# A fused attention and two-layer gated MLP kernel: loads reordered, one attention tile moved two units later, constants split, and rms_g applied in the rounding of x

## Chip, cores and metric

The kernel runs on one core of one Trainium2 chip. The metric is the device time of one execution in microseconds; the median of a few runs is what is compared, lower is better. TensorE runs at one of two granted clock levels, 1.2 or 2.4 GHz; the profile prints the granted clock of a stretch as a share of the higher one (0.50 and 1.00).

## What is computed

An mLSTM-like attention with exponential gates over 2 batches, 8 heads, 768 steps and 40 dimensions, then an RMS norm and two gated MLPs over 1536 rows (320 wide, 1536 hidden units):

```python
m_new = maximum(f + m, i)                      # per batch, head, step
C = exp(f + m - m_new) * C + exp(i - m_new) * outer(v, k)
n = exp(f + m - m_new) * n + exp(i - m_new) * k
y = sigmoid(o) * (C @ q) / maximum(abs(n @ q), 1.0)

x = rows(y)                                    # 1536 x 320
xn = x / sqrt(mean(x * x) + 1e-6) * rms_g
x = (silu(xn @ w_gate) * (xn @ w_val)) @ w_out      # part 0
out = (sigmoid(x @ w2_gate) * (x @ w2_val)) @ w2_out # part 1
```

## The kernel before

**Tiles.** The 768 steps are cut into six chunks of 128. Chunk c of batch b is tile t = 2c + b, so there are 12 tiles. In each tile the attention is a 128 x 128 matrix of weighted scores per head plus a product with the carried state. Tiles 0 and 1 are done before the MLP begins; tiles 2 to 11 are done between pieces of the MLP. Each tile ends with the normalised rows `y[t % 2]`, their root mean square (`ssq`, `rstd`), a turn of the rows into columns that also scales them (`turn_x`, a matmul with the diagonal matrix `by_root`), and the rounding of the result into a high and a low part (`round_x` on ScalarE, `rest_x` on VectorE), because every fp32 product of the MLP is made of fp32r products of parts.

**Units.** The MLP is cut into 79 units (`UNIT_LIST`): unit u takes one slice of 128 hidden units for one block of columns. Units 0 to 6 and 7 to 13 take the first seven slices for 256 columns each; units 14 to 18 take the other five slices for 512 columns; then come five blocks of 12 units of 512 columns. For each unit TensorE makes `gate_products(u)` and `value_products(u)` (8 matmuls each) and, one unit late, `result_products(u - 1)` (8 matmuls). In between, ScalarE takes the tanh (or silu, sigmoid), VectorE multiplies (`gate_hidden`, `value_hidden`), ScalarE rounds (`round_hidden`) and VectorE takes the rest (`rest_hidden`). `gate_products(u + 1)` waits for `gate_hidden(u)`, which frees the one gate bank of PSUM.

**Tables.** What else goes on in a unit stands in tables. `SCORE_AT` gives the unit in which TensorE makes the scores of a tile, `OWN_AT` (one unit later) where its outputs are made, summed (`combine`, `update_state`) and normalised, `TURN_AT` where its rows are turned into columns of x, `EXP_AT` (one unit before the scores) where the first half of its exponentials is taken, and `PREP_AT` the units in which the third and later slices of the first layer's weights are rounded (`round_gv`, `round_wo` on ScalarE, `rest_gv` on VectorE, `rest_wo` on GpSimd). Every engine walks the units in its own order and waits on semaphores.

**Gate rows.** The running maxima and sums of the gates are scans along a row of 32 partitions, in three parts: chunk 0, chunk 1 and chunks 2 to 5 (`PARTS`). For part 2, VectorE takes the maxima in unit 0 (`stabiliser(2)`), GpSimd makes three passes of 32 x 512 in unit 1 (`less_m(2)`, `keep_logs(2)`, L354 to L372), VectorE sums in unit 2 (`sum_logs(2)`, L702), GpSimd subtracts (`less_log(2)`, L380), VectorE and ScalarE make `weight_rows(2)`, three exponentials and `decays(2)` in unit 3, and TensorE turns all of it into columns in unit `COLS_UNIT` = 4 (`turn_gates(2)`, L996 and L1002); `take_columns(2)` copies them out. The sums are also stored to DRAM (`keep_logs(2)` of SyncE, L267), from where each tile's row is loaded broadcast over the partitions (`load_logs`, L274) and masked on GpSimd by one 128 x 1024 addition (`ban_logs`, L395).

**Loads.** SyncE issues nearly all loads from one list in program order, and stands at each of them until its wait is over. In unit 2 the list has the store of part 2's sums, then the next tile's logs, then the weights of unit 3. Weight buffers are two deep (`gv_raw`, `wo_raw`). Constants (`consts`, 137.5 KB with the identity and the causal mask `banned`) and `rms_g` broadcast over the partitions (`gain_row`) come from ScalarE's queue. GpSimd multiplies y by `gain_row` (`gain_y`, `gain_tail`, L404 and L408) ahead of `turn_x`, and ahead of the root in its own order. It also makes the second tile's spread of the gate rows (`first_spread(1)`, L388); VectorE makes the first tile's.

## Time and profile before

| | us |
|---|---|
| median of 3 runs | 507.85 |
| lowest and highest run | 506.64, 509.77 |
| the profiled execution, its own time | 504.91 |
| span of the profiled execution | 503.1 |

TensorE is busy for 93% of the span, VectorE for 47%, ScalarE for 37% and GpSimd for 17%. A share of the span is a mean over stages with different limits, so it is read by stage: which wait ends last there. The span lies 1.8 us below the execution's own time and 4.75 us below the median. A wait in the profile is given with the engine that ended it; the code of a wait for several semaphores names the one that came last.

### The profile page before, as it was taken

Reading aid. Unit: us, or ns where it says so; the run is one execution under the profiler, and the core shown is the slowest. Engines: PE = TensorE matmul, PEld = TensorE weight load, DVE = VectorE, ACT = ScalarE, POOL = GpSimd, SP = SyncE. Lnnn points to the kernel's source line nnn. Section 1 sums busy time; section 2 is a strip of 40 time slices with the busy share of each in tenths; the row PEclk is TensorE's granted clock in tenths of the full one; section 3 lists DMA queues with packets and bytes.
Section 4 is the critical chain, followed back from the end, with each engine's and each line's share of the span. In section 5 each row is a group of like instructions: output and inputs, shape, how many; then the busy total and the mean of one; then the engine's idle time right before and its main releaser. Section 6 shows DMA issues by size and latency. Waiting matters only on the chain.

```text
span 503.1 us, 7904 instructions
## 1 busy us (share of the span) xinstructions
...
## 2 busy tenths in 40 slices
...
GB/s 220 149 231 48 274 78 88 153 113 154 78 52 76 40 68 54 1 1 0 59 89 99 124 78 0 1 0 0 1 53 1 0 1 0 52 2 0 1 0 52
DMA packets 16228, 31.32 MB, mean 62 GB/s; under 512 B 1968, under 2 KB 9856, under 8 KB 16192
## 3 DMA queue, kind: packets, MB, share of 16 engines
...
## 4 chain that ended last, share of the span: by engine, by line
PE 72%; issue 13%; POOL 5%; DVE 4%; DMA 3%; ACT 2%; SPq 0%; POOLq 0%; DVEq 0%; ACTq 0%
PE gv_bank L1110 44%; PE y_bank L1161 5%; PE y_bank L1162 5%; PE y_bank L1163 5%; PE tail_bank L1170 3%; PE tail_bank L1169 3%; POOL logs L395 1%; DMA qk_sb<-qk 1%; DMA gv_raw<-wgv 1%; PE att_bank L1046 1%; PE tail_bank L1098 1%; POOL wo_split L439 1%; PE att_bank L1057 1%; POOL yg L404 1%; POOL rstd L431 1%
## 5 line engine op out<-in xcount | busy, mean ns | idle before, releaser
L1110 PE MATMUL gv_bank<-x_hi,gv_split 128*128 128x512 f32 (+1 forms) x790 | 245.4, 379 | 11.0 <-DVE hid L867 8.5
L1110 PEld LDWEIGHTS gv_bank<-x_hi,gv_split 128*128 128x128 f32 x790 | 147.1, 192 | 39.1 <-issue 9.0
L1110 PE MATMUL gv_bank<-x_lo,gv_split 128*128 128x512 f32 (+1 forms) x474 | 176.1, 374 | 0.0
L575 ACT ACTIVATE hid_hi<-hid 128x512 fp32r<-128x512 f32 (+1 forms) x79 | 47.1, 596 | 156.2 <-DVE hid L880 90.5
L1110 PEld LDWEIGHTS gv_bank<-x_lo,gv_split 128*128 128x128 f32 x474 | 91.1, 192 | 14.7
L880 DVE TENSOR_TENSOR hid<-hid,gv_bank 128x512 f32<-128x512 f32 x48 | 33.0, 687 | 131.4 <-PE gv_bank L1110 131.4
L887 DVE TENSOR_TENSOR hid_lo<-hid,hid_hi 128x512 fp32r<-128x512 f32 (+1 forms) x79 | 59.7, 756 | 46.4 <-ACT hid_hi L575 46.4
L568 ACT ACTIVATE hid<-gv_bank 128x512 f32<-128x512 f32 (+1 forms) x79 | 43.8, 555 | 96.0 <-PE gv_bank L1110 95.8
L1161 PE MATMUL y_bank<-hid_hi,wo_split 128*128 128x512 f32 (+1 forms) x158 | 59.4, 376 | 1.9 <-DVE x_lo L900 1.5
L1163 PE MATMUL y_bank<-hid_hi,wo_split 128*128 128x512 f32 (+1 forms) x158 | 59.0, 374 | 1.0 <-issue 1.0
L1162 PE MATMUL y_bank<-hid_lo,wo_split 128*128 128x512 f32 (+1 forms) x158 | 59.0, 373 | 0.0
L1161 PEld LDWEIGHTS y_bank<-hid_hi,wo_split 128*128 128x128 f32 x158 | 30.2, 191 | 7.9 <-issue 1.9
L1163 PEld LDWEIGHTS y_bank<-hid_hi,wo_split 128*128 128x128 f32 x158 | 30.3, 192 | 6.2 <-issue 1.2
L1162 PEld LDWEIGHTS y_bank<-hid_lo,wo_split 128*128 128x128 f32 x158 | 30.4, 192 | 5.1
L404 POOL TENSOR_TENSOR yg<-rows_y,gain_row 128x320 f32<-128x320 f32 x12 | 10.8, 898 | 117.9 <-DVE rows_y L824 104.5
L1169 PE MATMUL tail_bank<-hid_hi,wo_split 128*128 128x512 f32 (+1 forms) x79 | 29.5, 373 | 0.0
L1170 PE MATMUL tail_bank<-hid_lo,wo_split 128*128 128x512 f32 (+1 forms) x79 | 29.4, 372 | 0.0
L867 DVE SCALAR_TENSOR_TENSOR hid<-hid,gv_bank 128x512 f32<-128x512 f32 (+1 forms) x31 | 17.4, 560 | 23.6 <-ACT hid L568 23.4
L511 ACT ACTIVATE prob<-logs,a_col 128x128 f32<-128x128 f32 x80 | 25.3, 388 | 0.0
L395 POOL TENSOR_TENSOR logs<-logs,consts 128x1024 f32<-128x1024 f32 x10 | 23.9, 2394 | 3.3 <-DMA logs<-log_store 3.3
L850 DVE TENSOR_TENSOR gv_split<-gv_raw,gv_split 128x512 fp32r<-128x512 f32 x24 | 16.9, 703 | 15.9 <-ACT w_tail L550 15.9
L876 DVE SCALAR_TENSOR_TENSOR hid<-hid,gv_bank 128x512 f32<-128x512 f32 (+1 forms) x31 | 17.5, 565 | 13.8 <-PE gv_bank L1110 12.6
...
## 6 DMA issues: line engine op xcount, KB each, us to landing
...
qk_sb<-qk SPq DMA_DIRECT2D x24, 160.0 KB
wo_raw<-wo SPq DMA_DIRECT2D x24, 160.0 KB, 3.1
...
gate<-og SPq DMA_DIRECT2D x12, 160.0 KB, 2.3
k_sb<-k SPq DMA_DIRECT2D x10, 160.0 KB, 5.5
...
```

What stands on the lines that cost most here:

```text
L395: nc.gpsimd.tensor_tensor(logs[t % 2][:], logs[t % 2][:], banned.unsqueeze(1).broadcast_to([P, H, L]), ALU.add).then_inc(logs_banned, 1)
L511: ins = nc.scalar.activation(prob[t % 2][:, h], logs[t % 2][:, h], ACT.Exp, bias=a_col[:, t, h:h + 1])
L568: ins = nc.scalar.activation(hid[j][:, 0:size], g_ps[:, 0:size], func, scale=0.5 if tanh else 1.0)
L575: nc.scalar.activation(hid_hi[j][:, 0:size], hid[j][:, 0:size], ACT.Copy).then_inc(hi_done, 1)
L880: ins = nc.vector.tensor_tensor(h, h, v_ps[:, 0:size], ALU.mult)
L887: nc.vector.tensor_tensor(hid_lo[j][:, 0:size], hid[j][:, 0:size], hid_hi[j][:, 0:size].bitcast(F32), ALU.subtract).then_inc(lo_done, 1)
L1110: mm = pe.matmul(ps[:, 0:size], lhs, rhs, start=(i == 0), stop=(i == len(passes) - 1))
L1161: pe.matmul(out, w_hi, hi, start=first, stop=False)
L1162: pe.matmul(out, w_hi, lo, start=False, stop=False)
L1163: mm = pe.matmul(out, w_lo, hi, start=False, stop=last)
L1169: pe.matmul(out, w_end, hi, start=first, stop=False)
L1170: mm = pe.matmul(out, w_end, lo, start=False, stop=last)
```

## The change

1. **Loads.** In the list of SyncE the weights of the next unit now stand ahead of the store of part 2's sums, and a tile's loads come one unit later, in the order logs, v, k, gate, qk; the first loads are reordered. 2. **Sums of the gates.** `stabiliser(2)` moves ahead of unit 0, `less_m(2)` and `keep_logs(2)` on GpSimd ahead of unit 0, `sum_logs(2)` from unit 2 to unit 1. 3. **Tables.** Tiles 4, 5 and 6 have their scores in units 8, 11 and 13 instead of 6, 9 and 12; part 2's columns are turned in unit 5 instead of 4; some weights are prepared a unit earlier. 4. **Constants.** Only 19 columns come first, the identity and a three-column `gain_col` behind the masks, and `banned` from SyncE's list. 5. **rms_g.** GpSimd's two multiplications of a tile are gone; `turn_x` reads y itself (its last 64 columns in two matmuls), and `round_x` and `rest_x` take three pieces of 128 columns, each scaled by a column of `gain_col`. 6. **Spreads.** Both tiles' spreads of the gate rows are on VectorE, and TensorE makes the second tile's exponents before its scores. 7. **ban_logs** adds the mask in four pieces of 128 x 256.

```diff
-COLS_UNIT = 4
+COLS_UNIT = 5
-SCORE_AT = {1: 2, 3: 3, 6: 4, 9: 5, 12: 6, 15: 7, 18: 8, 21: 9, 24: 10, 27: 11}
+SCORE_AT = {1: 2, 3: 3, 8: 4, 11: 5, 13: 6, 15: 7, 18: 8, 21: 9, 24: 10, 27: 11}
-PREP_AT = dict(zip([0, 1, 2, 3, 4, 7, 9, 11, 13, 15], range(2, NF)))
+PREP_AT = dict(zip([0, 1, 2, 3, 4, 7, 9, 10, 12, 14], range(2, NF)))
...
             for u in range(0, PART1 + 1):
-                if u == 2:
-                    keep_logs(2)
-                if u in OWN_AT:
-                    t = OWN_AT[u]
-                    if t + 2 < NT:
-                        load_logs(t + 2)
                 gv, out = weight_steps(u + 1)
                 for n in gv:
                     load_gv(n)
                 for n in out:
                     load_wo(n)
...
+                if u == 2:
+                    keep_logs(2)
+                if u - 1 in OWN_AT:
+                    t = OWN_AT[u - 1]
                     if t + 2 < NT:
+                        load_logs(t + 2)
                         load_v(t + 2)
...
             def ban_logs(t):
-                nc.gpsimd.tensor_tensor(logs[t % 2][:], logs[t % 2][:], banned.unsqueeze(1).broadcast_to([P, H, L]),
-                                        ALU.add).then_inc(logs_banned, 1)
+                for h in range(0, H, 2):
+                    ins = nc.gpsimd.tensor_tensor(logs[t % 2][:, h:h + 2], logs[t % 2][:, h:h + 2],
+                                                  banned.unsqueeze(1).broadcast_to([P, 2, L]), ALU.add)
+                ins.then_inc(logs_banned, 1)
...
             def round_x(t):
                 act.wait_ge(xt_done, t + 1)
+                for m in range(3):
+                    ins = nc.scalar.activation(x_hi[:, m, bass.ts(t, P)], xt_ps(t)[:, P * m:P * m + P], ACT.Copy,
+                                               scale=gain_col[:, m:m + 1])
+                ins.then_inc(xhi_done, 1)
...
             def rest_x(t):
                 dve.wait_ge(xhi_done, t + 1)
+                for m in range(3):
+                    ins = nc.vector.scalar_tensor_tensor(
+                        out=x_lo[:, m, bass.ts(t, P)], in0=xt_ps(t)[:, P * m:P * m + P], scalar=gain_col[:, m:m + 1],
+                        in1=x_hi[:, m, bass.ts(t, P)].bitcast(F32), op0=ALU.mult, op1=ALU.subtract)
+                ins.then_inc(xlo_done, 1)
...
             def turn_x(t):
-                for m in range(3):
-                    mm = pe.matmul(xt_ps(t)[:, P * m:P * m + P], yg[:, P * m:P * m + P], by_root[:], start=True, stop=True)
+                for m in range(2):
+                    pe.matmul(xt_ps(t)[:, P * m:P * m + P], y[t % 2][:, P * m:P * m + P], by_root[:], start=True, stop=True)
+                for i in range(2):
+                    mm = pe.matmul(xt_ps(t)[R * i:R * i + R, 2 * P:3 * P], y[t % 2][:, 2 * P:DM], by_root[:], start=True,
+                                   stop=True)
```

The list of SyncE from the fourth weight slice on, before (`gv_raw` and `wo_raw` are the weights; `log_store` is the DRAM copy of the sums):

```order
L278 DMA gv_raw<-wgv 128x768
L282 DMA wo_raw<-wo 128x320
L253 DMA v_sb<-v 128x336
L262 DMA k_sb<-k 128x320
L248 DMA qk_sb<-qk 40x1024 x2
L257 DMA gate<-og 128x320
L278 DMA gv_raw<-wgv 128x768
L282 DMA wo_raw<-wo 128x320
L267 DMA log_store<-log_row 16x4x128
L274 DMA logs<-log_store 128x1024
L278 DMA gv_raw<-wgv 128x768
L282 DMA wo_raw<-wo 128x320
```

The same stretch of SyncE's list in the changed kernel:

```order
L277 DMA gv_raw<-wgv 128x768
L281 DMA wo_raw<-wo 128x320
L273 DMA logs<-log_store 128x1024
L252 DMA v_sb<-v 128x336
L261 DMA k_sb<-k 128x320
L256 DMA gate<-og 128x320
L247 DMA qk_sb<-qk 40x1024 x2
L277 DMA gv_raw<-wgv 128x768
L281 DMA wo_raw<-wo 128x320
L277 DMA gv_raw<-wgv 128x768
L281 DMA wo_raw<-wo 128x320
L266 DMA log_store<-log_row 16x4x128
```

The store of the sums stood ahead of the sixth weight slice (`gv_raw` for unit 3) and now stands behind it.

VectorE in unit 2 and at the start of unit 3, before (L824 ends the normalising of tile 2, L850 and L852 are `rest_gv(4)`, L702 is the sum of part 2, L867 is `gate_hidden(3)`):

```order
L824 SCALAR_TENSOR_TENSOR rows_y<-gate,y 128x320
L850 TENSOR_TENSOR gv_split<-gv_raw,gv_split 128x2x256
L852 TENSOR_TENSOR gv_split<-gv_raw,w_tail 128x2x128
L702 SCALAR_TENSOR_TENSOR log_row<-keep,keep_log 32x512
L867 SCALAR_TENSOR_TENSOR hid<-hid,gv_bank 128x256
```

VectorE from the end of unit 1 to `combine` of tile 2 in the changed kernel (L828 and L830 are `rest_gv(3)`, L679 is the sum of part 2, L845 is `gate_hidden(2)`):

```order
L765 TENSOR_TENSOR prob<-att_bank,prob 128x1024
L865 TENSOR_TENSOR hid_lo<-hid,hid_hi 128x256
L828 TENSOR_TENSOR gv_split<-gv_raw,gv_split 128x2x256
L830 TENSOR_TENSOR gv_split<-gv_raw,w_tail 128x2x128
L679 SCALAR_TENSOR_TENSOR log_row<-keep,keep_log 32x512
L845 SCALAR_TENSOR_TENSOR hid<-hid,gv_bank 128x256
L776 TENSOR_TENSOR inter<-att_bank,r_col 128x336
```

The sum stood between the fifth weight slice and `gate_hidden(3)`, and now stands one unit earlier, ahead of `gate_hidden(2)`.

TensorE at the end of unit 4 and in unit 5 of the changed kernel (L1075 and L1077 are `turn_x(2)`, L977 and L983 `turn_gates(2)`; before, `turn_gates(2)` stood in unit 4 behind its value products and `turn_x(2)` after it):

```order
L1150 MATMUL tail_bank<-hid_lo,wo_split 128x256
L1075 MATMUL tail_bank<-by_root,rows_y 128x128 x2
L1077 MATMUL tail_bank<-by_root,rows_y 64x128 x2
L1090 MATMUL gv_bank<-x_hi,gv_split 128x256
...
L977 MATMUL tail_bank<-consts,a_row 128x16 x4
L977 MATMUL tail_bank<-consts,w_row 128x16 x3
L977 MATMUL tail_bank<-consts,r_row 128x16 x4
```

The columns of x of tile 2 now come ahead of the columns of the gates, which share their bank: `turn_gates(2)` waits until `rest_x(2)` has read it (`BEFORE_COLS` is 3 instead of 2).

## Rows read from the trace of the kernel before

**Rows 1.** Busy time by stretch: PE, PEld, DVE, ACT, POOL us (count), PE clock, DMA share, GB/s.
```profile
26.40:124.50 98.10, 77.23 (x912) 71.66 (x913) 64.53 (x130) 44.12 (x126) 48.33 (x57) 0.86 0.46 146
50.00:73.50 23.50, 14.73 (x133) 13.68 (x133) 10.27 (x25) 6.08 (x16) 7.41 (x9) 0.50 0.56 188
...
200.00:300.00 100.00, 100.00 (x514) 82.69 (x513) 52.24 (x103) 43.69 (x89) 3.36 (x6) 1.00 0.18 57
```

**Rows 2.** Timeline of TensorE: start us, us, line, what, xcount, [idle before <- releaser].
```profile
8.51 1.89 PE L1046 MATMUL y_bank<-qk_sb 40*128 40x128 f32 x16 [2.47 <-DMA qk_sb<-qk]
26.47 0.36 PE L1110 MATMUL gv_bank<-x_hi,gv_split 128*128 128x256 f32 x1 [1.26 <-DVE x_lo L841]
50.11 0.55 PE L1110 MATMUL gv_bank<-x_hi,gv_split 128*128 128x256 f32 x1 [3.22 <-DVE hid L867]
62.09 0.57 PE L996 MATMUL tail_bank<-consts,a_row 16*128 16x16 f32 x4 [4.38 <-ACT c_gate L616]
65.48 0.41 PE L1170 MATMUL tail_bank<-hid_lo,wo_split 128*128 128x256 f32 x1
70.16 1.62 PE L1098 MATMUL tail_bank<-by_root,yg 128*128 128x128 f32 x6 [4.26 <-DVE c_col L764]
75.34 0.28 PE L1110 MATMUL gv_bank<-x_hi,gv_split 128*128 128x256 f32 x1
112.79 0.83 PE L1098 MATMUL tail_bank<-by_root,yg 128*128 128x128 f32 x6
```

**Rows 3.** Timeline of SyncE's queue in units 2 and 3: start us, us to issue, DMA.
```profile
34.26 0.42 SPq L282 DMA_DIRECT2D wo_raw<-wo  x1
49.68 0.34 SPq L267 DMA_DIRECT2D log_store<-log_row  x1
```

**Rows 4.** Timeline of ScalarE, units 0 to 3.
```profile
25.24 0.49 ACT L535 ACTIVATE x_hi<-tail_bank 128x384 fp32r<-128x384 f32 x1 [0.68 <-PE tail_bank L1098]
47.30 1.26 ACT L511 ACTIVATE prob<-logs,a_col 128x128 f32<-128x128 f32 x4
48.47 0.36 ACT L568 ACTIVATE hid<-gv_bank 128x256 f32<-128x256 f32 x1
57.33 0.63 ACT L548 ACTIVATE gv_split<-gv_raw 128x512 fp32r<-128x512 f32 x1 [6.39 <-DMA gv_raw<-wgv]
```

**Rows 5.** Timeline of VectorE: the sum of part 2, `gate_hidden` of units 4, 7, 8, two `rest_hidden`.
```profile
47.92 1.73 DVE L702 TENSOR_TENSOR_SCAN log_row<-keep,keep_log 32x512 f32<-32x512 f32 x1
62.24 0.42 DVE L867 SCALAR_TENSOR_TENSOR hid<-hid,gv_bank 128x256 f32<-128x256 f32 x1
83.21 0.42 DVE L867 SCALAR_TENSOR_TENSOR hid<-hid,gv_bank 128x256 f32<-128x256 f32 x1 [1.74 <-ACT hid L568]
91.59 0.41 DVE L867 SCALAR_TENSOR_TENSOR hid<-hid,gv_bank 128x256 f32<-128x256 f32 x1
93.01 3.00 DVE L887 TENSOR_TENSOR hid_lo<-hid,hid_hi 128x256 fp32r<-128x256 f32 x1 [0.48 <-ACT hid_hi L575]
98.14 0.42 DVE L887 TENSOR_TENSOR hid_lo<-hid,hid_hi 128x256 fp32r<-128x256 f32 x1
```

**Rows 6.** DMA issues of 0 to 25 us: issuing queue, count, KB, us to landing.
```profile
gain_row<-gains ACTq DMA_DIRECT2D x1, 160.0 KB, 6.1
consts<-const ACTq DMA_DIRECT2D x1, 137.5 KB, 2.2
```

**Rows 7.** The page's traffic line: GB/s in 40 slices of 12.6 us.
```profile
GB/s 220 149 231 48 274 78 88 153 113 154 78 52 76 40 68 54 1 1 0 59 89 99 124 78 0 1 0 0 1 53 1 0 1 0 52 2 0 1 0 52
```

**Rows 8.** Timeline of GpSimd: a row of tile 1, a 128 x 256, a `less_m`, a `ban_logs`.
```profile
22.13 1.06 POOL L404 TENSOR_TENSOR yg<-rows_y,gain_row 128x320 f32<-128x320 f32 x1 [1.65 <-PE y_bank L1098]
25.00 0.72 POOL L439 TENSOR_TENSOR wo_split<-wo_raw,wo_split 128x256 fp32r<-128x256 f32 x1
39.46 1.48 POOL L360 TENSOR_TENSOR fi_row<-fi_row,m_row 32x512 f32<-32x512 f32 x1
93.34 2.38 POOL L395 TENSOR_TENSOR logs<-logs,consts 128x1024 f32<-128x1024 f32 x1
```

More of the change, by code:

```diff
@@ L50 @@
 TANH_UNITS = ENDS[1]
[L52 removed]
+SCORE_AT = {1: 2, 3: 3, 8: 4, 11: 5, 13: 6, 15: 7, 18: 8, 21: 9, 24: 10, 27: 11}
 OWN_AT = {u + 1: t for u, t in SCORE_AT.items()}
[L54 removed]
+TURN_AT = {u + (3 if u < 14 else 2): t for u, t in SCORE_AT.items()}
 EXP_AT = {u - 1: t for u, t in SCORE_AT.items()}
 BEFORE_COLS = B + sum(u < COLS_UNIT for u in TURN_AT)
[L58 to L63 removed]
+PREP_AT = dict(zip([0, 1, 2, 3, 4, 7, 9, 10, 12, 14], range(2, NF)))
+C_TAIL, C_A, C_LOG, C_SEL = 0, 1, 2, 3
+C_IDENT = C_SEL + B * H
+C_BAN = C_IDENT + P
 C_END = C_BAN + L
@@ L196, in build @@
         cols_ps = lambda p: (tail_bank[:, 0], y_bank[:, 1], tail_bank[:, 1])[p]
-        gates_in, gates_rest, consts_in, masks_in, gains_in = (
-            sem(n) for n in ("gates_in", "gates_rest", "consts_in", "masks_in", "gains_in"))
+        gates_in, gates_rest, consts_in, ident_in, ban_in, masks_in, gains_in = (
+            sem(n) for n in ("gates_in", "gates_rest", "consts_in", "ident_in", "ban_in", "masks_in", "gains_in"))
         qk_in = [sem(f"qk_in{n}") for n in range(3)]
@@ L339, in _ @@
                         load_gate(t + 2)
+                    if t + 3 < NT:
+                        load_qk(t + 3)
             for n in range(B1 - B0):
@@ L491, in _ @@
             nc.scalar.activation(act_warm[:], half_pow[:], ACT.Exp)
-            act.dma_start(gain_row[:], gains.broadcast_to([P, DM])).then_inc(gains_in, 16)
+            act.dma_start(ident, const[:, C_IDENT:C_BAN]).then_inc(ident_in, 16)
+            act.dma_start(gain_col[:], gains).then_inc(gains_in, 16)
             def first_masks():
@@ L527, in turn_root @@
             def turn_root(t):
+                if t == 0:
+                    act.wait_ge(ident_in, 16)
                 act.wait_ge(rstd_done, t + 1)
@@ L918, in _ @@
             first_spread(0, 1)
+            first_spread(1, 0)
+            first_spread(1, 1)
             weight_rows(0)
+            early_weigh(0, 0)
+            early_weigh(0, 1)
             stabiliser(1)
-            for t in range(B):
-                early_weigh(t, 0)
-                early_weigh(t, 1)
+            early_weigh(1, 0)
+            early_weigh(1, 1)
             normalise(0)
@@ L930, in _ @@
             weight_rows(1)
+            stabiliser(2)
             rest_x(1)
@@ L995, in turn_gates @@
                     for c in range(c0, end):
-                        mm = pe.transpose(cols_ps(p)[:, at:at + B * H], row[0:B * H, c, :], consts[0:B * H, 0:B * H])
+                        mm = pe.transpose(cols_ps(p)[:, at:at + B * H], row[0:B * H, c, :], ident[0:B * H, 0:B * H])
                         at += B * H
@@ L1184, in _ @@
             own_outputs(1, 1).then_inc(att_out, 1)
+            pe.wait_ge(ident_in, 16)
             turn_gates(0)
@@ L1263, in gate_value @@
         return w.reshape(2, 3, P, NF, P).transpose(3, 2, 0, 1, 4)
+    gain = weights["moe_rms_g"]
     data = {
@@ L1267 @@
         "fi_in": np.tile(np.stack([f_gate.reshape(B * H, CH, L), i_gate.reshape(B * H, CH, L)], axis=1), (2, 1, 1, 1)),
-        "gains": weights["moe_rms_g"].reshape(1, DM),
+        "gains": np.concatenate([gain, gain[2 * P:DM]]).reshape(3, P).T,
         "const": constants(), "masks": mask_factors(),
```

86 lines of the change are left out of this document (23 added, 63 removed).

## The prediction

> **What bounds the kernel now.** I read the busy time by stretch first. From 200 to 300 us TensorE is busy for 100.00 of 100 us, and so it goes on to the end, so nothing on another engine counts there. From 26.4 to 124.5 us, which is units 0 to 14, it is busy for 77.23 of 98.10 us at a granted clock of 0.86, and from 50 to 73.5 us for 14.73 of 23.50 us at 0.50, the lower level of 1.2 GHz [rows 1]. The time to be won lies in the first 125 us, and most of it around 50 to 73 us.
>
> Next the timeline of TensorE with the waits. The reader is to see four places [rows 2]: 2.47 us for the first q and k, gate products of unit 4 at 50.11 after 3.22 us for `gate_hidden`, the turn of part 2's gate rows at 62.09 after 4.38 us, and `turn_x(2)` at 70.16 after 4.26 us for the copies of those columns. The gate products of unit 6 start at 75.34.
>
> What stands behind them is read on the other engines. SyncE issues the weights of output slice 4 at 34.26 and then stands at the store of part 2's sums until 49.68, ahead of the next weights [rows 3]. So ScalarE waits 6.39 us and rounds them at 57.33 [rows 4]. The store waits for the sum on VectorE, at 47.92 for 1.73 us [rows 5], which stands in unit 2 and also delays `gate_hidden(3)` there.
>
> **Part by part.** I follow the start of the gate products on TensorE.
>
> *Start.* `rms_g` now takes 1.5 instead of 160 KB, and 64 of 137.5 KB of constants (the mask) go behind [rows 6]: some 222 KB fewer ahead of q and k. At 220 GB/s, the rate of the first slice, that is 1.0 us, and at 274, the highest of the first five, 0.8 [rows 7]. If the two queues don't hinder each other, nothing is won. I take 0.9, nearer to the rates. In the tail of this stage the multiplication of 1.06 us on GpSimd goes, which stands ahead of tile 1's root [rows 8]. Against it, `round_x` in three pieces costs more: four 128 x 128 exponentials take 1.26 us [rows 4], so three pieces some 0.97 against 0.49 us [rows 4]; `rest_x` in pieces I put at 0.2 us more, from 0 to 0.5 by the same ratio. The sum is -0.9 - 1.06 + 0.48 + 0.2 = -1.3 us, which I round to -1.2: gate products of unit 0 at 25.3 instead of 26.47 [rows 2]. The spreads moved from GpSimd cost VectorE two more operations, beside TensorE's scores, so nothing; without this cover 1.4 us.
>
> The Trainium skill has in "DMA: Bandwidth & Descriptors", section "Issuing engines are not separate DMA queues", that DMAs of all engines run on the same 16 DMA engines and interleave. By it the 0.9 us are won; without it the start gains 0.3 us. The landing of q and k will tell, and no row here does.
>
> *Units 0 to 3.* With the sum gone from unit 2, `gate_hidden(3)` waits for its tanh, which starts at 48.47 and takes 0.36, behind 1.26 us of exponentials [rows 4], instead of for the sum's end at 49.65: -1.1 us. With the start, unit 4's gate products come at 47.8 instead of 50.11 [rows 2]. The wait there stays, since ScalarE's chain is last. The sum itself now adds up to 1.73 us to VectorE in unit 1; there TensorE has the outputs of tile 2 and a unit's products to do, and the maxima (moved ahead of unit 0, into a wait for `round_x(1)`) make room. Without that cover it costs 1.7 us. On GpSimd three passes like the one of 1.48 us [rows 8], 4.4 us in all, now stand ahead of `rest_wo(2)` and of `weigh_v(2)`, for which TensorE's state sums of tile 2 wait. GpSimd had idle time there, waiting for ScalarE's rounding, and TensorE is busy with a unit of its own. That cover is thin: 0 to +4.4 us, and I take 0.
>
> *Units 3 and 4.* The weights of unit 3 go out when their buffer is free, near 38 us, so the 6.39 us wait [rows 4] is gone. What follows it on ScalarE and VectorE (rounding, `weight_rows(2)`, three exponentials) is the same, so `gate_hidden(4)` moves from 62.24 [rows 5] by 6.39 and 1.1 us to 54.7. TensorE by then has done value products and results, and `turn_x(2)` no longer waits for the gate columns: unit 5's gate products start near 56.3.
>
> *What is late next.* Unit 4 holds the outputs of tile 3, a weight slice and now `round_x(2)`. From `gate_hidden(7)` at 83.21 to `gate_hidden(8)` at 91.59, a unit with outputs and weights, it is 8.4 us before [rows 5]. So `rest_x(2)` ends near 54.7 + 8.1 = 62.8, and `turn_gates(2)` in unit 5 waits for it. TensorE is through with the 16 products of unit 5 some 2 us after their start, at 58.3: a wait of 4.5 us is left of the two of 4.38 and 4.26 us. From 62.09 to 65.89 TensorE turned the gates and made results, 3.8 us at the lower clock [rows 2]; I take 3.5 here. Unit 6's gate products start at 66.3 instead of 75.34: -9.0 us.
>
> *From unit 6 on.* Up to unit 17 TensorE does the same work as before: four tiles' scores, outputs and turns. Two units with outputs and weights of 8.4 us are left among the short ones (9 and 12; the second with 1.26 us of exponentials in its chain), where three tiles were; tile 6 now falls into a unit of 512 columns, where TensorE has more of its own. I take -0.5 us, from +2 (a full wait more) to -3 (two of three waits gone).
>
> *ban_logs in four.* A 128 x 256 operation of GpSimd takes 0.72 us [rows 8], four 2.9 instead of 2.38 us: 0.5 us a tile on an engine with slack (48.33 of 98.10 us [rows 1]). For it a `rest_hidden` no longer takes 3.00 instead of 0.42 us [rows 5] beside a mask of 2.38 us [rows 8]. TensorE had scores to do there, so I count 0, from -1.5 to +0.5.
>
> *turn_x in four matmuls.* Three take 0.83 us in six passes [rows 2]; two more passes are at most 0.28 us. For six tiles in the full part, 0 to +1.6 us; a narrow pass hides better, and I take +0.4. The pieces of `round_x` lie there under a full TensorE [rows 1] and cost nothing; without that cover, 0.5 us a tile.
>
> The Trainium skill in "VectorE: DVE Perf Modes", section "The TRN2 errata", gives ScalarE a fixed 172 cycles beside its elements from PSUM; its figures make three pieces an estimated 0.29 us dearer than one. The trace's 0.48 us has weighed more here; by the page the start would be 0.2 us better.
>
> Sum: -9.0 - 0.5 + 0.4 = -9.1 us. The profiled execution took 504.91, so 495.8; it lies 2.94 us below the median of 507.85, so the median to expect is 498.8.
>
> **Rivals.** *The wait moves on.* For it: TensorE's turn of the gates now stands behind `rest_x(2)`, and unit 12 has outputs, weights and exponentials together. If GpSimd's passes delay tile 2 by 2 us and units 9 and 12 cost 1.5 us more each, 4 to 5 us are left: 503.8. Against it: these chains were there before.
>
> *The clock comes back.* From 50 to 73.5 us TensorE was at 0.50 [rows 1]; its 14.73 us there would be 7.4 at the higher level. I have kept half of that. If the shorter waits keep the clock up and `rest_x(2)` is early by 2 us, 4 to 5 us more are won: 494. Against it: a wait of over 3 us is still there in units 3 and 5.
>
> *Slower: the clock stays low.* One mechanism, in units 4 to 14: before, the low clock ended only after TensorE had run without a break from 70.16 on [rows 2]. Of 77.23 busy us in 15 units some 7.4 were due to the low clock [rows 1], which leaves 4.7 us a unit, or 52 for eleven; at 0.50 it would be 103. By my count they take from 47.8 to 115, 67 us. So the full price is +36 us; half of it gives 517. It decides once the low clock covers a quarter more of that stretch than I count, 9.1 of 36. For it: waits now come every three units. Against it: before had more of them and 0.86 over the whole stage [rows 1]. The Trainium skill, "TensorE: Matmul & The Clock Gate", section "HAM oscillation", says that idle gaps throttle the array again; the 0.50 behind the waits agrees.
>
> *It doesn't do what it says.* The weights are now behind no store, but if their buffer comes free late (VectorE's `rest_gv(3)` delayed by the sum), ScalarE waits again: 6 us are given back, 504.8.
>
> **How the numbers follow.** Forecast 0.60 (496 to 502), wait moves on 0.18, clock comes back 0.14, slower 0.04, not what it says 0.04. The bound that a measurement can tell is 1%, here 5.1 us: 502.8 and 512.9. Faster takes the forecast, the clock and a sixth of the first rival: 0.77. Same takes the rest of it and the last: 0.19. Slower 0.04. The range from 493 to 505.5 leaves out the slow rival, some of the edges of the first two, and ends that would need all bounds on one side.
>
> **What would show it.** Right: no wait for weights on ScalarE near 50 us; the store on SyncE near 41; unit 4's gate products at 47 to 49 us, unit 6's at 64 to 68; a wait of 3 to 6 us ahead of the gates' turn, ended by `rest_x`; `rest_hidden` under 1.2 us beside the mask. Wrong: unit 6's gate products behind 71 us, a new wait for `vw` or for a DMA, or 0.50 beyond 80 us.

## The result and the profile after

| | before | after |
|---|---|---|
| median of 4 runs each, on one chip | 507.25 | 501.94 |
| lowest and highest run | 506.37, 509.77 | 501.72, 502.43 |
| the profiled execution, its own time | 504.91 | 501.87 |
| its span | 503.1 | 499.7 |
| ratio, 95% interval | | 0.9893 (0.9857 to 0.9928) |

The change wins 5.3 us. The forecast was 498.8, so 3.1 us of what it counted on are missing. The two profiled executions lie 3.0 us apart, 3.4 in span; the stages below add up to that. Ratios and intervals, here and below, leave out executions more than 1.5% above the fastest of their kernel; medians take all.

Busy time by stretch of the changed kernel, with the columns of [rows 1], and two stretches at the lower clock:

```profile
25.00:37.00 12.00, 9.75 (x64) 8.96 (x63) 7.34 (x12) 6.36 (x18) 11.22 (x15) 0.50 0.81 239
26.40:124.50 98.10, 81.36 (x901) 74.05 (x900) 60.16 (x129) 46.82 (x139) 42.15 (x63) 0.88 0.44 136
50.00:73.50 23.50, 16.30 (x180) 15.31 (x181) 12.44 (x35) 7.66 (x23) 5.89 (x9) 0.85 0.52 154
92.00:98.00 6.00, 6.00 (x36) 5.55 (x36) 4.10 (x6) 3.94 (x13) 5.23 (x8) 0.50 0.61 213
200.00:300.00 100.00, 100.00 (x515) 82.23 (x514) 52.76 (x107) 47.29 (x97) 1.10 (x2) 1.00 0.17 57
```

From 50 to 73.5 us the clock is 0.85 instead of 0.50. Yet the stage of units 0 to 14 as a whole is at 0.88 instead of 0.86: the lower level is now mainly from 25 to 37 us and from 92 to 98 us.

Timeline of TensorE of the changed kernel, columns as in [rows 2] (L1024 scores, L1090 gate and value products, L977 turn of the gate rows, L1075 and L1077 `turn_x`):

```profile
6.55 1.16 PE L1024 MATMUL y_bank<-qk_sb 40*128 40x128 f32 x16
21.26 0.35 PE L1090 MATMUL gv_bank<-x_hi,gv_split 128*128 128x256 f32 x1 [1.98 <-DVE x_lo L819]
30.27 2.08 PE L1024 MATMUL att_bank<-qk_sb 40*128 40x128 f32 x16 [1.83 <-issue]
47.93 0.35 PE L1090 MATMUL gv_bank<-x_hi,gv_split 128*128 128x256 f32 x1 [2.12 <-DVE hid L845]
62.33 0.58 PE L977 MATMUL tail_bank<-consts,a_row 16*128 16x16 f32 x4 [5.27 <-issue]
65.94 0.41 PE L1090 MATMUL gv_bank<-x_hi,gv_split 128*128 128x256 f32 x1
72.59 0.36 PE L1090 MATMUL gv_bank<-x_hi,gv_split 128*128 128x256 f32 x1 [1.94 <-issue]
90.44 0.35 PE L1090 MATMUL gv_bank<-x_hi,gv_split 128*128 128x256 f32 x1 [2.35 <-DVE hid L845]
225.39 0.60 PE L1075 MATMUL tail_bank<-by_root,rows_y 128*128 128x128 f32 x4
225.92 0.44 PE L1077 MATMUL tail_bank<-by_root,rows_y 128*64 128x128 f32 x4
226.29 0.50 PE L1090 MATMUL gv_bank<-x_hi,gv_split 128*128 128x512 f32 x1
```

The gate products of units 0, 4 and 6 are at 21.26, 47.93 and 65.94; before they were at 26.47, 50.11 and 75.34 [rows 2]. SyncE, ScalarE and VectorE from unit 3 on show why the stretch from unit 4 to unit 6 is 7.2 us shorter (the last row of VectorE, `rest_hidden`, and that of GpSimd, the mask beside it, are for E4):

```profile
37.40 0.33 SPq L277 DMA_DIRECT2D gv_raw<-wgv  x1
37.99 0.33 SPq L281 DMA_DIRECT2D wo_raw<-wo  x1
39.06 0.34 SPq L266 DMA_DIRECT2D log_store<-log_row  x1
```
```profile
48.71 0.62 ACT L525 ACTIVATE gv_split<-gv_raw 128x512 fp32r<-128x512 f32 x1
60.47 0.86 ACT L512 ACTIVATE x_hi<-tail_bank,gain_col 128x128 fp32r<-128x128 f32 x3
```
```profile
53.30 0.42 DVE L845 SCALAR_TENSOR_TENSOR hid<-hid,gv_bank 128x256 f32<-128x256 f32 x1
61.36 0.87 DVE L819 SCALAR_TENSOR_TENSOR x_lo<-tail_bank,gain_col,x_hi 128x128 fp32r<-128x128 f32 x3 [0.27 <-ACT x_hi L512]
80.82 1.74 DVE L865 TENSOR_TENSOR hid_lo<-hid,hid_hi 128x256 fp32r<-128x256 f32 x1
```
```profile
79.45 2.82 POOL L386 TENSOR_TENSOR logs<-logs,consts 128x256 f32<-128x256 f32 x4
```

The weights are issued at 37.40, ahead of the store, and ScalarE rounds them at 48.71 without a wait; before it waited 6.39 us [rows 4]. `gate_hidden(4)` comes at 53.30 instead of 62.24 [rows 5], and `rest_x(2)` ends at 62.23, just ahead of the gates' turn at 62.33.

### The profile page after: what moved, and what is told of

It is laid out like the page before. It is cut to its first block, busy times and chain, and to the rows that moved or that the text cites. A ratio compares the mean times of both kernels' runs of the same rounds, so it can differ in the third digit from the quotient of the medians.

```text
span 499.7 us, 7997 instructions
## 1 busy us (share of the span) xinstructions
PE 471.7 (94%) x3101; PEld 389.4 (78%) x3103; DVE 232.4 (47%) x452; ACT 190.5 (38%) x433; POOL 73.0 (15%) x116
## 4 chain that ended last, share of the span: by engine, by line
PE 76%; issue 9%; DVE 6%; ACT 4%; POOL 3%; DMA 2%; DVEq 0%; ACTq 0%; POOLq 0%
PE gv_bank L1090 47%; PE y_bank L1141 6%; PE y_bank L1143 6%; PE y_bank L1142 6%; PE tail_bank L1149 3%; PE tail_bank L1150 3%; POOL logs L386 2%; PE att_bank L1035 2%; PE att_bank L1024 1%; ACT prob L483 1%; PE att_bank L1048 1%; DMA logs<-log_store 1%; DMA log_store<-log_row 1%; PE tail_bank L1075 1%; PE att_bank L1061 1%
## 5 line engine op out<-in xcount | busy, mean ns | idle before, releaser
L1090 PE MATMUL gv_bank<-x_hi,gv_split 128*128 128x512 f32 (+1 forms) x790 | 246.7, 381 | 11.6 <-DVE hid L845 7.7
L1090 PEld LDWEIGHTS gv_bank<-x_hi,gv_split 128*128 128x128 f32 x790 | 148.1, 193 | 41.6 <-issue 11.9
L1090 PE MATMUL gv_bank<-x_lo,gv_split 128*128 128x512 f32 (+1 forms) x474 | 176.8, 375 | 0.0
L1090 PEld LDWEIGHTS gv_bank<-x_lo,gv_split 128*128 128x128 f32 x474 | 91.7, 193 | 14.7
L865 DVE TENSOR_TENSOR hid_lo<-hid,hid_hi 128x512 fp32r<-128x512 f32 (+1 forms) x79 | 54.3, 687 | 46.4 <-ACT hid_hi L552 46.4
L386 POOL TENSOR_TENSOR logs<-logs,consts 128x256 f32<-128x256 f32 x40 | 28.9, 752 | 4.4 <-DMA logs<-log_store 4.4
L845 DVE SCALAR_TENSOR_TENSOR hid<-hid,gv_bank 128x512 f32<-128x512 f32 (+1 forms) x31 | 17.4, 561 | 23.5 <-ACT hid L545 23.4
L410 POOL TENSOR_TENSOR rstd<-ssq,half_pow 128x1 f32<-128x1 f32 x12 | 6.8, 568 | 115.8 <-ACT squares L496 115.8
L828 DVE TENSOR_TENSOR gv_split<-gv_raw,gv_split 128x512 fp32r<-128x512 f32 x24 | 17.7, 739 | 12.2 <-ACT w_tail L527 12.2
```

Source lines behind the costliest of these rows:

```text
L386: ins = nc.gpsimd.tensor_tensor(logs[t % 2][:, h:h + 2], logs[t % 2][:, h:h + 2], banned.unsqueeze(1).broadcast_to([P, 2, L]), ALU.add)
L865: nc.vector.tensor_tensor(hid_lo[j][:, 0:size], hid[j][:, 0:size], hid_hi[j][:, 0:size].bitcast(F32), ALU.subtract).then_inc(lo_done, 1)
L1090: mm = pe.matmul(ps[:, 0:size], lhs, rhs, start=(i == 0), stop=(i == len(passes) - 1))
```

## The experiments

Twelve kernels ran, the first eight in two groups of four and the last four together, each group on one chip beside the kernel before. Two facts hold for all. First, one kernel's executions differ: the changed kernel itself took 498.67 to 507.72 us in 12 runs of the last group (E9), 498.67 to 505.17 in the eight that its ratio uses, and the intervals of the ratios are 0.3 to 0.5% to either side, some 1.5 to 2.7 us. So a difference of 1 or 2 us is read from stages of the profiles, not from the medians. Second, the kernel before took 509.16, 509.72 and 508.27 us in the three groups, not 507.25, so an expectation in us, counted from 501.9, is compared with the ratio times 507.25, the column "scaled". The table gives, from the timeline of TensorE, the start of unit 0's gate products and the time between the starts of later ones.

| kernel | ratio (95%) | scaled | unit 0 | 0 to 2 | 2 to 4 | 4 to 6 | 6 to 18 | 7 to 18 | 18 to 30 |
|---|---|---|---|---|---|---|---|---|---|
| before | 1 | 507.25 | 26.47 | 9.86 | 13.78 | 25.23 | 69.78 | 63.55 | 84.53 |
| after, first profile | 0.9893 (0.9857 to 0.9928) | 501.8 | 21.26 | 14.59 | 12.08 | 18.01 | 74.99 | 68.34 | 85.36 |
| E9 after again | 0.9897 (0.9852 to 0.9943) | 502.0 | 24.25 | 15.12 | 11.83 | 18.07 | 74.86 | 68.37 | 85.35 |
| E1 old places | 0.9928 (0.9891 to 0.9965) | 503.6 | 24.51 | 12.91 | 12.30 | 20.45 | 73.29 | 66.23 | 85.36 |
| E3 sum in unit 2 | 0.9915 (0.9884 to 0.9945) | 502.9 | 24.32 | 10.41 | 14.57 | 19.02 | 75.28 | 68.31 | 85.42 |
| E4 mask in one | 0.9933 (0.9901 to 0.9965) | 503.9 | 21.68 | 15.03 | 11.94 | 17.93 | 75.01 | 68.41 | 85.42 |
| E5 constants whole | 0.9895 (0.9845 to 0.9946) | 501.9 | 24.55 | 16.15 | 11.92 | 18.07 | 74.93 | 68.38 | 85.38 |
| E6 rms_g on GpSimd | 0.9817 (0.9765 to 0.9869) | 498.0 | 25.83 | 15.26 | 11.71 | 17.39 | 72.25 | 66.62 | 84.53 |
| E7 fill ahead of unit 0 | 0.9883 (0.9838 to 0.9927) | 501.3 | 24.50 | 12.94 | 12.42 | 18.29 | 72.93 | 65.67 | 85.36 |
| E8 fill in three waits | 0.9842 (0.9789 to 0.9894) | 499.2 | 25.39 | 13.86 | 12.54 | 19.49 | 71.44 | 65.66 | 85.36 |
| E10 three turns | 0.9877 (0.9824 to 0.9930) | 501.0 | 26.80 | 13.01 | 12.90 | 18.30 | 71.86 | 65.00 | 84.43 |
| E11 three turns, filled | 0.9766 (0.9722 to 0.9809) | 495.4 | 21.03 | 11.17 | 16.35 | 17.34 | 71.68 | 65.00 | 84.44 |
| E12 rms_g on GpSimd, filled | 0.9750 (0.9710 to 0.9790) | 494.6 | 23.50 | 12.87 | 12.43 | 16.77 | 69.62 | 64.08 | 84.53 |

From unit 18 on every kernel has the same tiles behind it. Between units 6 and 18 the loss against before is 5.2 and 5.1 us in the two profiles of the changed kernel; that is the question of most runs.

**E1 and E2, the places of the tiles.**

```diff
-COLS_UNIT = 5
+COLS_UNIT = 4
-SCORE_AT = {1: 2, 3: 3, 8: 4, 11: 5, 13: 6, 15: 7, 18: 8, 21: 9, 24: 10, 27: 11}
+SCORE_AT = {1: 2, 3: 3, 6: 4, 9: 5, 12: 6, 15: 7, 18: 8, 21: 9, 24: 10, 27: 11}
```

E1 has both edits, with the matching turns and weights of before; E2 has the first alone. The title speaks of one tile, but three are moved: tiles 4 and 5 by two units, tile 6 by one.

> The changed kernel with the tables of before: scores of tiles 4, 5, 6 in units 6, 9, 12, the columns of part 2 in unit 4, weights prepared as before. Theory (the late places of the tiles give back what the loads win): the kernel is no slower than the changed one, 498 to 502 us, and the gain at the start of unit 15's gate products (6.8 us against before) is kept better. Rival (the late places win by themselves, and the loss behind unit 6 is the low clock's): 503 to 506 us, 1 to 4 us slower than the changed kernel.

> The changed kernel with the columns of part 2 turned in unit 4, ahead of the turn of tile 2, the new places kept. Theory (the 5.27 us wait for rest_x of tile 2 ahead of the gates' turn costs real time): the wait is gone or under 2 us, gate products of unit 6 come 2 to 4 us before 65.94, and the end is 500 to 501.5 us. Rival (another wait, for the exponentials of the gates, takes its place): gate products of unit 6 within 1 us of 65.94 and the end within 0.7 us of 501.9.

E1 took 504.33 us beside 509.16 of before, and E2 505.75 (0.9941, 0.9907 to 0.9974, scaled 504.3). Neither is faster than the changed kernel. E1 takes 20.45 us from unit 4 to 6 (the gates' turn stands in unit 4 there, and a wait of 3.61 us ahead of `turn_x(2)`) against 18.01, and 73.29 from 6 to 18 against 74.99, together 93.7 against 93.0. So the late places don't give the gain back: the theory fails. With the old places E1 is still 3.5 us slower than before from unit 6 to 18, so most of the loss lies elsewhere. The clock differs (0.58 in E1 and 0.87 after from unit 4 to 6), so these stages don't give the price of the places. The rival's 1 to 4 us are there in the ratio (1.6 to 1.8), but the intervals overlap and the stages show 0.7. In E2 the 5.27 us wait went, and one of 7.34 us stood ahead of `turn_x(2)` in the profiled execution, of 511.64 us, from which only the order of the waits is read: the rival's side, since the wait only changes its place.

**E3, the sums back in units 0 to 2.**

```diff
-                if u == 1:
+                if u == 2:
                     sum_logs(2)
...
-            less_m(2)
-            keep_logs(2)
```

The three passes on GpSimd stand in unit 1 again and the maxima in unit 0.

> The changed kernel with the maxima, GpSimd's three passes and the sum of part 2 back in units 0, 1 and 2; the order of the loads stays new. Theory (the order of the loads alone takes the 6.39 us wait away, the sum's move is worth its 1 to 2 us in unit 2): ScalarE has no wait for weights near 50 us, unit 4's gate products come 1 to 2 us later than 47.93, and the end is 502 to 503.5 us. Rival (the sum's move is what matters, by the chain from the sum to the gates' columns): the end is 505 us or more.

It took 504.8 us beside 509.16, scaled 502.9, in the theory's range. SyncE, then ScalarE, around unit 3 of E3:

```profile
39.59 0.33 SPq L281 DMA_DIRECT2D wo_raw<-wo  x1
48.87 0.34 SPq L266 DMA_DIRECT2D log_store<-log_row  x1
```
```profile
50.04 0.61 ACT L526 ACTIVATE gv_split<-gv_raw 128x512 fp32r<-128x512 f32 x1
```

The store waits for the sum until 48.87, as before [rows 3], but the weights went out ahead of it and ScalarE waits for nothing. So the new order of the loads takes the 6.39 us away without the sum's early place; no run puts the old order back. The sum's early place saves 2.5 us from unit 2 to 4 and 1.0 from 4 to 6 against the first profile (2.2 and 0.7 by E7), but costs 2.5 us from unit 0 to 2, against E7 at a like clock (12.94 us at 0.87 against 10.41 at 0.84). From unit 0 to 6 it is 44.0 us in E3, 43.7 in E7 and 44.7 and 45.0 in the changed kernel: as a whole the move of the sums wins nothing that shows. The theory's 1 to 2 us up to unit 4 fail: from unit 0 to 4 E3 is the shorter one. The scores of tile 2, first in E7 and then in E3:

```profile
32.82 1.16 PE L1024 MATMUL att_bank<-qk_sb 40*128 40x128 f32 x16 [2.98 <-issue]
```
```profile
31.62 1.16 PE L1025 MATMUL att_bank<-qk_sb 40*128 40x128 f32 x16 [1.00 <-issue]
```

Some 2.0 of the 2.5 us are this wait. VectorE and then GpSimd of E7 show where it comes from:

```profile
29.64 1.43 DVE L828 TENSOR_TENSOR gv_split<-gv_raw,gv_split 128x512 fp32r<-128x512 f32 x1 [0.25 <-ACT w_tail L527]
30.99 1.48 DVE L830 TENSOR_TENSOR gv_split<-gv_raw,w_tail 128x256 fp32r<-128x256 f32 x1
32.40 0.32 DVE L809 COPY state<-att_bank 104x168 f32<-104x168 f32 x1
```
```profile
29.07 1.45 POOL L357 TENSOR_TENSOR fi_row<-fi_row,m_row 32x512 f32<-32x512 f32 x1
30.48 1.70 POOL L366 TENSOR_TENSOR keep_log<-fi_row,m_row 32x512 f32<-32x512 f32 x1
```

The same two operations in E3, where GpSimd stood idle until 30.54 and then had two short operations of `rest_wo`:

```profile
30.13 0.69 DVE L829 TENSOR_TENSOR gv_split<-gv_raw,gv_split 128x512 fp32r<-128x512 f32 x1 [0.49 <-ACT w_tail L528]
30.74 0.54 DVE L831 TENSOR_TENSOR gv_split<-gv_raw,w_tail 128x256 fp32r<-128x256 f32 x1
```

Each of VectorE's operations in E7 ends 0.5 and 0.3 us after a pass of GpSimd has ended (30.52 and 32.18). Together they take 1.7 us longer, and the copy of the state, for which the scores of tile 2 wait, comes late by that. The Trainium skill has in "SBUF — State Buffer", section "SBUF: two separate sides", that VectorE with two SBUF inputs and a GpSimd operation that reads SBUF share a pair of ports, and that the one that starts second is blocked for the whole instruction of the other. These rows agree within 0.3 us: blocked until 30.52 and 32.18 and then as long as in E3, the two would end at 31.21 and 32.72; they end at 31.07 and 32.47.

**E4, the mask in one piece.** `ban_logs` as before, one 128 x 1024.

> The changed kernel with the mask added in one piece of 128 x 1024. Theory (a slowed rest_hidden lies beside TensorE's scores): rest_hidden takes 2.3 to 3.0 us again beside the mask, and the end is within 0.7 us of 501.9. Rival (it is on the path of the short units): 503 to 504.5 us.

505.4 us beside 509.16. The scaled time is 2 us above the changed kernel's, with intervals that overlap; but all stages from unit 4 on are within 0.1 us of it, and `rest_hidden` beside the mask took 1.30 us at the most, not 2.3 to 3.0. So the form of the mask makes no difference that the stages show, and the 3.00 us of [rows 5] did not come back with it. The mask on GpSimd and `rest_hidden` on VectorE in E4:

```profile
80.05 2.40 POOL L385 TENSOR_TENSOR logs<-logs,consts 128x1024 f32<-128x1024 f32 x1
```
```profile
81.42 1.30 DVE L863 TENSOR_TENSOR hid_lo<-hid,hid_hi 128x256 fp32r<-128x256 f32 x1
```

`rest_hidden` ends 0.27 us behind the mask here, at 82.72, and 0.29 us behind the mask in four in the changed kernel, at 82.56; in all nine such places of up to 256 columns in before, the changed kernel and E4 it ends 0.27 to 0.29 us behind it. The four pieces don't let VectorE in between. How long `rest_hidden` takes follows from how much of the mask is left when it starts.

**E5, the constants whole.**

```diff
-            act.dma_start(consts[:, 0:C_IDENT], const[:, 0:C_IDENT]).then_inc(consts_in, 16)
+            act.dma_start(consts[:], const).then_inc(consts_in, 16)
```

The transfers that the identity and the mask have of their own in the changed kernel are gone.

> The changed kernel with the constants in one transfer of 137.5 KB ahead of the masks, as before. Theory (the first q and k come early because less is ahead of them, and TensorE goes from its warm-up to the scores without a break, which keeps the higher clock): the first scores wait again, 1 to 2.5 us, the clock from 8 to 18 us falls to 0.50 to 0.6, unit 0's gate products start at 23.5 to 26 instead of 21.26; at the end of unit 2 this is gone, and the end is within 1 us of 501.9. Rival (the start reaches the end in full): 505 to 507 us.

502.93 us beside 509.72, the time of the changed kernel by the ratio, as the theory has it. Unit 0 came at 24.55, in the theory's range, but so did it without the edit (24.25 in E9, at the same clock of 0.72 from 8 to 20 us). The first scores did wait, 0.84 us, but started at 6.31, sooner than 6.55 (the warm-up was shorter). So these 64 + 64 KB are not what held q and k before. Nor are the 160 KB of `rms_g` by themselves: E6 and E12 below load them, and their first scores start at 6.55 and 6.27 without a wait. The order of the first loads was not tried apart.

**E6 and E10, rms_g and the turn.** E6 takes part 5 of the change back: GpSimd multiplies by `rms_g`, the roundings take one piece, the turn three matmuls. E10 keeps the pieces and takes only the fourth matmul away:

```diff
+                nc.gpsimd.tensor_copy(y[t % 2][:, DM + 1:3 * P + 1], y[t % 2][:, 2 * P + 1:DM + 1]).then_inc(tail_copied, 1)
...
-                for m in range(2):
-                    pe.matmul(xt_ps(t)[:, P * m:P * m + P], y[t % 2][:, P * m:P * m + P], by_root[:], start=True, stop=True)
-                for i in range(2):
-                    mm = pe.matmul(xt_ps(t)[R * i:R * i + R, 2 * P:3 * P], y[t % 2][:, 2 * P:DM], by_root[:], start=True,
-                                   stop=True)
+                for m in range(3):
+                    mm = pe.matmul(xt_ps(t)[:, P * m:P * m + P], y[t % 2][:, P * m + 1:P * m + P + 1], by_root[:],
+                                   start=True, stop=True)
```

> The changed kernel with rms_g multiplied on GpSimd ahead of the turn, the roundings of x in one piece and the turn in three matmuls, as before (rms_g again 160 KB). Theory (the pieces cost little under a full TensorE, two more passes of the turn at most 0.28 us a tile; GpSimd's 1.06 us counts only in the start): 501 to 503 us, unit 0's gate products 0 to 1 us later than 21.26. Rival (the pieces and the four matmuls give the gain back behind unit 6): 499 to 500.5 us, faster than the changed kernel.

> The changed kernel with turn_x in three matmuls: GpSimd copies the last 64 columns of y behind themselves, 128 x 64 a tile, and the third matmul reads 128 columns; rms_g stays in the pieces of the rounding. Theory (the two more passes stand on a full TensorE and cost 0.28 us a tile from unit 4 on, 2 to 2.8 us for the tiles 2 to 11): from the start of unit 18's gate products to that of unit 30 it takes 84.5 us as before instead of 85.36, and the end is 1.5 to 3 us below the control. Rival (the pieces of the roundings and not the passes are what was lost against the run with rms_g on GpSimd): 85.4 us there, the end within 0.7 us of the control.

E6 took 501.06 us beside 509.72, 0.9817: some 4 us faster than the changed kernel by the ratios, the rival's side and beyond its range (the intervals overlap by 0.1%). E10 took 502.2 beside 508.27 of before; its ratio of 0.9877 lies by E9's 0.9897 with overlapping intervals, so the stage decides. The turn of tile 11 in E10 and the gate products behind it, columns as above:

```profile
226.72 0.83 PE L1079 MATMUL tail_bank<-by_root,rows_y 128*128 128x128 f32 x6
227.30 0.48 PE L1092 MATMUL gv_bank<-x_hi,gv_split 128*128 128x512 f32 x1
```

From the turn's start to the gate products it is 0.58 us here and 0.90 in the changed kernel (225.39 to 226.29). From unit 18 to 30 stand four turns, three of them under a full TensorE; that of tile 8 has a wait for `gate_hidden` behind it, which takes up the two passes. With six passes each that stretch takes 84.43 to 84.53 us in before, E6, E10, E11 and E12, with eight passes 85.35 to 85.42 in all others: 0.93 us from E10 to the changed kernel, 0.31 us for each of the three, the two passes in full. The pieces of the rounding are a second cost, and unit 7 shows it. Gate products of unit 7 in E6:

```profile
75.82 0.35 PE L1104 MATMUL gv_bank<-x_hi,gv_split 128*128 128x256 f32 x1 [1.22 <-issue]
```

The same in E10, with the pieces and the turn of E6:

```profile
77.87 0.36 PE L1092 MATMUL gv_bank<-x_hi,gv_split 128*128 128x256 f32 x1 [1.92 <-issue]
```

Unit 7 is the first of its columns and needs `x_lo` of tile 3, so TensorE waits 1.94 us for it in the changed kernel, 1.92 in E10 and 1.22 in E6, as before.

**E7 and E8, the clock.** Both add matmuls on constants, which feed nothing, into waits of TensorE: E7 8 ahead of unit 0, E8 also 20 ahead of the gates' turn and 9 ahead of unit 11.

```diff
             turn_x(1)
+            keep_clock_up(8, y_bank[:, 1])
             for u in range(UNITS):
```

> The changed kernel with 8 matmuls on constants more on TensorE ahead of unit 0, in its 1.98 us wait for rest_x; they feed nothing. Theory (the clock falls at 23.3 us because of that wait, and what the start won is lost at the lower clock until 37 us): the clock from 25 to 37 us is 0.8 to 1.0, state_sums of tile 2 start 2 to 5 us before 37.50, and the end is 498 to 501 us. Rival (units 0 to 2 are bound by ScalarE, VectorE and GpSimd, the clock only fills the waits): state_sums of tile 2 within 1 us of 37.50, the end within 0.7 us of 501.9.

> As the run before, with 20 more such matmuls in the 5.27 us wait ahead of the gates' turn in unit 5, and 9 in the 2.35 us wait ahead of unit 11. Theory (the clock that falls after these waits costs 2 to 4 us each): the clock from 62 to 68 and from 92 to 98 us (places shifted by what is won) is 0.9 to 1.0, and the end is 3 to 7 us below the changed kernel, 495 to 499 us. Rival (other engines' chains bound these units): within 1 us of the run before.

E7 took 502.32 us beside 509.72, E8 502.13. In E7 the clock from 25 to 37 us was 0.87, and units 0 to 2 took 12.94 instead of 14.59 and 15.12 us, 1.7 to 2.2 less; unit 0 itself began later than in the first profile, so tile 2 did not come sooner than 37.50, and at the end nothing can be measured. In E8 the clock from 92 to 98 us stayed up:

```profile
92.00:98.00 6.00, 5.52 (x44) 4.01 (x44) 3.49 (x7) 4.84 (x15) 2.77 (x5) 1.00 0.60 180
```

The fall there has a price in the table: after, E9, E4 and E5, all at the lower level for a time between 90 and 104 us, and E3, with two shorter falls (0.86 from 92 to 104 us, 0.72 from 110 to 116), take 68.3 to 68.4 us from unit 7 to 18; E8, where the wait was filled, and E7, where it did not fall, take 65.7. That is 2.7 us for one fall. A wait there does not always bring one: E7 and E10 have no matmuls in it and kept 1.00. The 20 matmuls ahead of the gates' turn (19 of them on record) were too many:

```profile
65.00 4.26 PE L990 MATMUL att_bank<-fill 128*128 128x512 bf16 x19
69.20 0.42 PE L978 MATMUL tail_bank<-consts,a_row 16*128 16x16 f32 x4
```

`rest_x(2)`, for which the turn waits, ended at 66.17, so they held the turn up by 3.0 us; units 4 to 6 took 19.49 us, 1.2 more than in E7.

**E9, E11 and E12.** E9 is the changed kernel; E11 is E10, and E12 is E6, with matmuls in nine places, as told in the expectation.

> The changed kernel itself once more, on another chip than its first runs and beside the three runs that follow. Theory (the chip's clock falls at other places in each execution, so the start is a matter of chance): its ratio to the kernel before is 0.985 to 0.993 as at first, but single executions spread over 4 us or more, and unit 0's gate products in this profile lie anywhere from 21 to 27 us. Rival (the early start belongs to the change): gate products of unit 0 within 0.5 us of 21.26 again.

> As the run before, with matmuls on constants in TensorE's waits: 2 and 1 in the first exponents, 6 ahead of unit 0, 6 ahead of the scores of tile 2, 8, 5, 9 and 8 ahead of units 4, 7, 11 and 14, and 10 ahead of the gates' turn; they feed nothing. Theory (each fall of the clock before unit 15 costs 2 to 4 us and follows a wait): granted clock of 0.9 or more over the whole stretch from 20 to 125 us, and 2 to 5 us below the run before. Rival (the waits are set by the other engines, so a faster TensorE waits longer): within 1 us of the run before.

> rms_g on GpSimd, roundings in one piece and three matmuls a turn, with the same matmuls in the waits. Theory: as the filled run before or up to 1.5 us faster (one piece a rounding), 5 to 8 us below the control, about 0.975 of the kernel before. Rival: GpSimd's two multiplications of a tile, in front of the turn, give the pieces' gain back: within 0.7 us of the run without fills, 0.982 of the kernel before.

E11 took 497.09 us (494.53 to 497.83) and E12 495.59 (495.12 to 496.62), beside 504.95 of E9 and 508.27 of before. E12 is 2.5% faster than before and 1.5% faster than the change, with the lowest ratio of all (the interval of E11 overlaps it). Against the same kernels without fills that is 5.1 us (E10 to E11) and 0.0067 of the ratio, 3.4 us (E6 to E12); the intervals of the first pair lie apart, those of the second, from two groups of runs, overlap. Busy time from 20 to 125 us, first E9, then E12:

```profile
20.00:125.00 105.00, 84.77 (x954) 76.59 (x954) 66.78 (x145) 49.29 (x145) 47.89 (x68) 0.89 0.47 140
```
```profile
20.00:125.00 105.00, 94.28 (x1087) 80.48 (x1094) 69.79 (x140) 52.03 (x148) 59.11 (x87) 0.97 0.48 149
```

TensorE does more, at 0.97 instead of 0.89, and is done sooner. E11's expectation of 0.9 holds over the stretch (0.93), with one fall left (0.81 from 38 to 56 us, in its 16.35 us from unit 2 to 4). E9's rival is refuted: the same code started unit 0 at 24.25 us, not 21.26, with a clock of 0.72 from 8 to 20 us instead of 1.00. Busy time from 8 to 20 us in before, after, E9, E10, E11 and E12:

```profile
8.00:20.00 12.00, 11.15 (x109) 9.00 (x111) 7.35 (x16) 4.84 (x12) 3.98 (x7) 0.57 0.62 203
8.00:20.00 12.00, 10.70 (x119) 6.92 (x121) 10.90 (x28) 7.92 (x22) 5.17 (x9) 1.00 0.72 226
8.00:20.00 12.00, 11.00 (x106) 8.17 (x109) 9.17 (x24) 5.75 (x15) 2.35 (x6) 0.72 0.68 208
8.00:20.00 12.00, 11.29 (x96) 8.26 (x98) 8.28 (x21) 5.06 (x12) 2.45 (x6) 0.54 0.65 216
8.00:20.00 12.00, 11.66 (x124) 7.76 (x124) 11.20 (x28) 8.16 (x23) 5.57 (x10) 1.00 0.68 231
8.00:20.00 12.00, 9.91 (x110) 6.51 (x112) 10.27 (x27) 6.22 (x15) 5.36 (x9) 1.00 0.78 236
```

The two turns ahead of unit 0 in E12, where GpSimd multiplies by `rms_g`:

```profile
17.73 0.91 PE L1093 MATMUL y_bank<-by_root,yg 128*128 128x128 f32 x6 [1.43 <-POOL yg L402]
21.31 0.94 PE L1093 MATMUL tail_bank<-by_root,yg 128*128 128x128 f32 x6 [1.38 <-POOL yg L402]
```

So in the start, at one clock, E11 is 2.5 us ahead of E12 (21.03 against 23.50; 1.0 us of it is a wait of VectorE in E12 for the DMA of the gate rows), while from unit 6 to 18 E12 is 2.1 us ahead of E11.

## Why the prediction was right or wrong

*Start: wrong in size and in kind.* Predicted 1.2 us sooner; the profile shows 5.2, E9 2.2. Most of that is the clock of the execution and not the change: with 0.57 from 8 to 20 us before and 0.54 in E10, unit 0 started at 26.47 and 26.80, with 0.72 (E9) at 24.25 and with 1.00 at 21.26. What part 5 of the change is worth in the start shows only at equal clock, in single profiles: 2.5 us from E12 to E11 at 1.00, 1.6 from E6 to E9 at 0.72, against the 0.4 of my terms (1.06 less 0.48 and 0.2). Of the working, the 0.9 us for q and k were too little (2.0 us, 8.51 to 6.55), but neither the constants (E5) nor the 160 KB of `rms_g` (E6, E12) are the reason by themselves. `round_x` in pieces takes 0.85 to 0.89 us against my 0.97 (three quarters of 1.26 would have been 0.95) and 0.49 before, `rest_x` 0.87 against 0.56. By the estimate from the Trainium skill, "VectorE: DVE Perf Modes", section "The TRN2 errata", three pieces of `round_x` come to 0.78 us; the measurement lies between that and mine.

*Units 0 to 3: the time right by luck, its parts wrong.* Unit 4 was to come at 47.8 and came at 47.93 (51.20 in E9). But from unit 0 to 4 it took 26.7 us, 3.0 more than before where I had 1.1 less; the early start made up for it. For the 1.1 us the rows give 0.8 (49.65 less 48.83). Moving the sum saved more, 2.2 to 2.5 us by E3, and GpSimd's passes, which I counted as covered (0 to 4.4), cost 2.5. I looked for the cost in GpSimd's own queue (`rest_wo`, `weigh_v`); it lay on VectorE, blocked beside the passes. The lower clock from 25 to 37 us cost 1.7 to 2.2 more (E7).

*Units 3 and 4, What is late next: right in the stage.* `gate_hidden(4)` at 53.30 (54.7), `rest_x(2)` to 62.23 (62.8), a wait of 5.27 us (4.5) ahead of the gates' turn, unit 6 at 65.94 (66.3). From unit 4 to 6 it is 7.2 us less in both profiles; my terms make 6.7. The times themselves hold by the early start of that execution (unit 6 is at 69.27 in E9), and 54.7 leaves the 1.2 us of the start out. E3 shows that the order of the loads takes the wait for the weights away, without the sum's move. With the tables of before E1 has 20.45 us here, so up to 2.4 of the 7.2 us go with the tables, or with the clock, which was lower there.

*From unit 6 on: the step that failed.* I took -0.5, from +2 to -3, with +0.4 for the turn; it was +5.1 to +5.2 up to unit 18 and +0.8 to unit 30. Three things make it up. (1) One fall of the clock in units 11 and 12 costs 2.7 us (E7, E8). Before had a fall at that time too, but a shorter one, 0.72 from 92 to 98 us, so less than 2.7 are lost against it. I had seen the waits in units 9 and 12, and counted only the waits. (2) The turn's two passes are not hidden by "a narrow pass hides better": 0.31 us a turn wherever TensorE is full, 0.9 up to unit 30, and 0.7 from unit 7 to 18 (65.00 in E10 against 65.7 in E7, both without a fall). That is 1.6 us, the upper end of my range; where a wait stands behind the turn they cost nothing. (3) The pieces of the roundings were to "lie under a full TensorE and cost nothing". They lie in the short units' chains: E12 against E11 is 2.1 us shorter from unit 6 to 18, 1.1 of them up to unit 7, with the turns alike. Together that is 5.5 us up to unit 18, less before's own fall. The new places of the tiles, on which I spent the term, are not the loss: E1, without them, loses 3.5 us there; what they cost or save by themselves stays open.

*ban_logs in four: the 0 right (E4), the reason not.* `rest_hidden` was to take under 1.2 us beside the mask in four; it took 1.74, 1.21 and 1.44, and with the mask in one 1.30, 0.68 and 1.01. It waits for the end of the mask in either form.

*The rivals.* "The wait moves on" was nearest in time (503.8), but not by its mechanism: units 9 and 12 did not cost by their waits alone, but by the clock behind them. "Slower: the clock stays low" names that mechanism and overrates it: the fall in units 11 and 12 lasts 6 us, not half of the stretch. "The clock comes back" had its condition in part, 0.85 instead of 0.50 from 50 to 73.5 us, but `rest_x(2)` came only 0.6 us before my 62.8, so nothing more was won by it. "It doesn't do what it says" falls with the rows of SyncE.

What stays open: why q and k came sooner, since the constants and `rms_g` are each ruled out only by themselves; how much of the unfilled kernels' spread is the start's and how much the later falls'; what the old order of the loads would cost in the changed kernel; and the spreads (part 6), which no run takes back alone.
